# Fourier stage on operands of 128 rows: the 64-row first tile and the two-row Nyquist operand filled with zeros

## The chip, the core and the metric

The kernel runs on one core of one Trainium2 chip. The metric is the device time of one execution in microseconds; the median of three runs is compared. TensorE multiplies matrices (PE in the rows, its weight loads are PEld), VectorE (DVE), ScalarE (ACT) and GpSimd (POOL) do elementwise work, SyncE (SP) issues most of the transfers. Each engine works through its own list in order, and the lists meet at semaphores only.

## The reference

A causal-by-block attention (blocks of 64), then a block that adds the real part of a two-dimensional Fourier transform and an MLP, then a block with a low-rank mixing over the sequence and a second MLP. Batch B = 4, sequence S = 576, model width D = 512, eight heads of 64, hidden width 2048.

```python
attn_out = _attn_ref(q, k, v)                       # softmax(q k^T / 8, block mask) v
x = attn_out.transpose(0, 2, 1, 3).reshape(B, S, D)

X = np.fft.fft(np.fft.fft(x, axis=1), axis=2)       # the Fourier stage
u = x + np.real(X)
un = (u - mean(u)) / np.sqrt(var(u) + 1e-06)        # over the model width
x = u + np.maximum(un @ w_ch1, 0.0) @ w_ch2

u = x + ((x.transpose(0, 2, 1) @ U) @ V).transpose(0, 2, 1)
out = u + np.maximum(u @ w_ch1_2, 0.0) @ w_ch2_2
```

## The kernel before, in words

Four stages follow each other on TensorE: the attention, the Fourier stage, the first MLP (layer 0) and the mixing with the second MLP (layer 1). The Fourier stage lies between about 299 and 378 us.

**Layout.** The sequence of 576 is cut into NT = 5 tiles, the first of 64 rows (`tile_rows(0)` is 64) and four of 128. `x_att` holds the attention's output with a sequence tile's positions on the partitions; rows 64 to 127 of its tile 0 are set to zero once at the start (L866). The tables `cos_seq` and `sin_seq` [128, 5, 289] are built on the host from a zero array, so the rows of tile 0 past 64 are zero too. `x_flat` holds the same values as 18 tiles of 128 flattened positions by 512 columns (NF = 18, FPG = 9 for each group of two batches); SyncE moves them there (`flatten`, L593). GpSimd then folds `x_att` in place (`fold`, L704 to L722), batch by batch, the last one only once its move to `x_flat` has landed.

**The Fourier stage** runs over two groups g of two batches each. For a group TensorE does three things in this order:

- the Nyquist product (L1017): five matmuls, one for each sequence tile, with a weight of two columns (one per batch) against `cos_seq`. VectorE spreads the two rows of the result over `y_nyq` (L886 to L889, `y_nyq` is [2, 1152]); the first of these waits for the three small transfers `model`, `nyquist`, `batch_sel` (L627 to L629), counted together by `small_tables`;
- eight sequence products (L1029): for each batch and each half m of the width a cosine product into bank m and a sine product into bank 2 + m, five matmuls over the sequence tiles in each. For tile 0 both operands are cut to 64 rows. ScalarE reads the cosine results into `y_even` (L793), VectorE the sine results into `y_odd` (L902);
- nine model tiles (L1048, L1051): for each 128 flattened positions a product along the width. The even part is `y_even` half 0 by `model` part 0, then `y_nyq` by `nyquist` (two rows of contraction, L1051), then `y_even` half 1 by part 1, all into one bank; then two products of `y_odd` into another bank.

All operands are fp32, and the records show two matmul instructions for each matmul call.

**Followers of a model tile j.** VectorE adds the even bank to `x_flat` (L911, then the mirrored half L913); ScalarE copies the odd bank to `odd_copy[j % 2]` (L803), which waits for GpSimd's work on tile j - 2; VectorE subtracts the odd bank (L917) once the copy is done; GpSimd adds the mirrored copy (L750). TensorE may start tile j >= 2 only when L917 and L803 of tile j - 2 are done. GpSimd's list holds the fold of the last batch before its first L750. In group 1 VectorE also normalises the first three tiles for the MLP (L510, tiles 0 to 2) and computes their low halves (L447, tiles 4 to 6), and TensorE transposes them (L434, after tiles 3 to 5).

After the last model tile of group 1 TensorE goes on with the first MLP's up product (L405).

Of the kernel before, what the change touches and what calls it, by code (L numbers as in the profile page):

```python
# [30 lines left out]
P = 128  # L31
B, H, S, HD = 4, 8, 576, 64
# [30 lines left out]
def transform_tables():  # L63


    s, k = np.arange(S), np.arange(HALF)
    ang = 2 * np.pi * (np.outer(s, k) % S) / S
    seq = np.zeros((2, P, NT, HALF), np.float32)
    for t in range(NT):
        rows, a = tile_rows(t), tile_start(t)  # L70
        seq[0, :rows, t] = np.cos(ang[a:a + rows])
        seq[1, :rows, t] = np.sin(ang[a:a + rows])
    even, odd, d = np.arange(0, DH, 2), np.arange(1, DH, 2), np.arange(P)
    model = np.zeros((P, 4, len(even)), np.float32)
    for part, (wave, m) in enumerate(((np.cos, even), (np.cos, odd), (np.sin, odd), (np.sin, even))):
        model[:, part, :len(m)] = wave(2 * np.pi * (np.outer(d, m) % D) / D)
    model[0, 2, :len(odd)] = 1.0 - odd % 4 // 2 * 2
    nyquist = np.tile(1.0 - even % 4, (2, 1)).astype(np.float32)
    return seq, model, nyquist


def build(nc, qT, kT, v, w1a, w2a, w1b, w2b, u_mix, v_mix, seq_tab, model_tab, nyq_tab, sel_tab, out):
    with ExitStack() as ctx:
# [35 lines left out]
        y_even = sb("y_even", [P, 2, 2 * S], stack=transform)  # L119
        y_odd = sb("y_odd", [P, 2, 2 * S], stack=transform)  # L120
        odd_copy = sb("odd_copy", [P, 2, DH - 2], stack=transform)
        y_nyq = sb("y_nyq", [2, 2 * S], stack=transform)
        nyquist = sb("nyquist", [2, NEVEN], stack=transform)
        batch_sel = sb("batch_sel", [2, 2], stack=transform)
        model = sb("model", [P, 4, NEVEN], stack=transform)
        transform.close()
# [26 lines left out]
        for i in range(4, 8):  # L153
# [14 lines left out]
            sem, ("const_done", "qk_ready", "s_done", "max_done", "exp_done"))  # L168
        t_done, evA, evB, pv_done, norm_step, norm_done = map(
            sem, ("t_done", "evA", "evB", "pv_done", "norm_step", "norm_done"))  # L170
        fold_step, y_done, ev_even, ev_odd, nyq_done = map(
            sem, ("fold_step", "y_done", "ev_even", "ev_odd", "nyq_done"))
        p_done, q_done, add_step, low_step, odd_copied, u_low_done, u_high_done = map(
            sem, ("p_done", "q_done", "add_step", "low_step", "odd_copied", "u_low_done", "u_high_done"))
        w1_hi_done, w1_lo_done, w2_hi_done, w2_lo_done = map(
# [392 lines left out]
        with nc.Block() as block:  # L568
# [279 lines left out]
            def _(dve):  # L848
# [28 lines left out]
                dve_max(dve, 0, 2)  # L877
                attention_loop(dve, step)

                dve.wait_ge(small_tables, 48)  # L880
                dve.wait_ge(xf_in, XF_DMAS[B - 1])
                for g in range(B // 2):

                    dve.wait_ge(y_done, 9 * g + 1 + FREE1)
                    for b in range(2):
                        nc.vector.tensor_scalar(y_nyq[:, S * b:S * b + HALF], psum[4 + g][0:2, 0:HALF],  # L886
                                                batch_sel[:, b:b + 1], None, ALU.mult)
                        m = nc.vector.tensor_scalar(y_nyq[:, S * b + HALF:S * b + S], psum[4 + g][0:2, HALF - 2:0:-1],
                                                    batch_sel[:, b:b + 1], None, ALU.mult)  # L889
                    m.then_inc(nyq_done, 1)  # L890
                    if g:

                        dve.wait_ge(u_low_done, CT)
                        dve.wait_ge(u_high_done, CT)
                        for i in range(CT):
                            dve_stats(dve, i, i, i)

                    for b in range(2):
                        for m in range(2):
                            dve.wait_ge(y_done, 9 * g + 4 * b + 2 * m + 3 + FREE1)  # L900
                            src = psum[2 + m]
                            nc.vector.tensor_copy(y_odd[:, m, S * b:S * b + HALF], src[:, 0:HALF])  # L902
                            nc.vector.tensor_scalar(y_odd[:, m, S * b + HALF:S * b + S], src[:, HALF - 2:0:-1],
                                                    -1.0, None, ALU.mult).then_inc(ev_odd, 1)

                    for j in range(FPG):
                        n = FPG * g + j
                        even, odd = psum[4 + j % 2], psum[6 + j % 2]
                        u = x_flat[:, n, :]
                        dve.wait_ge(p_done, n + 1)  # L910
                        nc.vector.tensor_tensor(u[:, 0:DH], even[:, 0:DH], u[:, 0:DH], ALU.add  # L911
                                                ).then_inc(low_step, 1)
                        nc.vector.tensor_tensor(u[:, DH:D], even[:, DH - 2:0:-1], u[:, DH:D], ALU.add  # L913
                                                ).then_inc(add_step, 1)
                        dve.wait_ge(low_step, n + 1)
                        dve.wait_ge(odd_copied, n + 1)
                        nc.vector.tensor_tensor(u[:, 0:DH], u[:, 0:DH], odd[:, 0:DH], ALU.subtract  # L917
                                                ).then_inc(u_low_done, 1)
                        if g and j < CT:
                            dve_normed(dve, j, j, j)  # L920
                        if g and 0 <= j - CT - 1 < CT:
                            dve_in_lo(dve, j - CT - 1, 0, j - CT - 1)
# [54 lines left out]
            def _(pe):  # L977
# [30 lines left out]
                for g in range(B // 2):  # L1008

                    pe.wait_ge(fold_step, FOLD_STEPS * (2 * g + 2))  # L1010
                    mid = x_att[:, :, :, :].rearrange("p (b q) t c -> p b q t c", q=PPB)
                    if g:
                        pe.wait_ge(norm_done, NT * PAIRS)
                        pe.wait_ge(u_low_done, FPG - 1)
                    for t in range(NT):
                        rows = tile_rows(t)
                        mm = nc.tensor.matmul(psum[4 + g][0:2, 0:HALF], mid[0:rows, 2 * g:2 * g + 2, 3, t, 0],  # L1017
                                              cos_seq[0:rows, t, :], start=t == 0, stop=t == NT - 1)
                    mm.then_inc(y_done, 1)
                    for b in range(2):  # L1020
                        pe.wait_ge(fold_step, FOLD_STEPS * (2 * g + b + 1))
                        q = PPB * (2 * g + b)
                        for m in range(2):
                            for table, pair, bank, free in ((cos_seq, q + m, m, ev_even),
                                                            (sin_seq, q + 2 + m, 2 + m, ev_odd)):
                                pe.wait_ge(free, 4 * g + 2 * b + m + 1)
                                for t in range(NT):
                                    rows = tile_rows(t)
                                    mm = nc.tensor.matmul(psum[bank][:, 0:HALF], x_att[0:rows, pair, t, :],  # L1029
                                                          table[0:rows, t, :], start=t == 0, stop=t == NT - 1)  # L1030
                                mm.then_inc(y_done, 1)
                    pe.wait_ge(small_tables, 48)
                    pe.wait_ge(norm_done, NT * PAIRS)
                    pe.wait_ge(nyq_done, g + 1)

                    for j in range(FPG):
                        even, odd = psum[4 + j % 2], psum[6 + j % 2]
                        rows = slice(P * j, P * j + P)
                        if j in (0, NT - 1):
                            pe.wait_ge(ev_even, 4 * g + (4 if j else 2) + FREE)  # L1040
                            pe.wait_ge(ev_odd, 4 * g + (4 if j else 2) + FREE)
                        if j >= 2:
                            pe.wait_ge(u_low_done, FPG * g + j - 1)
                            pe.wait_ge(odd_copied, FPG * g + j - 1)

                        for dst, y, m, part, first in ((even, y_even, 0, 0, 0), (even, y_even, 1, 1, 1),
                                                       (odd, y_odd, 0, 2, 1), (odd, y_odd, 1, 3, 0)):
                            mm = nc.tensor.matmul(dst[:, first:DH:2], y[:, m, rows],  # L1048
                                                  model[:, part, 0:NEVEN - first], start=True, stop=part > 0)
                            if part == 0:  # L1050
                                nc.tensor.matmul(dst[:, 0:DH:2], y_nyq[:, rows], nyquist[:, :],  # L1051
                                                 start=False, stop=True)
                            if part % 2:
                                mm.then_inc(p_done if part == 1 else q_done, 1)
                        if g and 0 <= j - CT < CT:

                            pe_transpose_in(pe, j - CT, 0, j - CT)
# [96 lines left out]
```

## Time and profile before

| | us |
|---|---|
| median of 3 runs | 1222.24 (1220.13 to 1223.18) |
| span of the profiled execution | 1221.6 |
| TensorE busy | 1206.6 (99%) |
| VectorE busy | 444.5 (36%) |
| ScalarE busy | 498.7 (41%) |
| GpSimd busy | 696.5 (57%) |
| L1029, 160 matmuls | 46.4 |
| L1048 and L1051, 180 matmuls | 35.4 |
| L1017, 20 matmuls | 5.4 |

Busy time counts a pipelined matmul from its start to its modelled end, so neighbours overlap and a busy TensorE isn't one at its peak. The distance from one matmul's start to the next is the better measure of what one costs, and the timeline gives it. TensorE's granted clock is 0.999 over the span.

### The profile page before, as it was taken

How to read it: one execution, taken by the hardware profiler on the slowest of the kernel's cores; microseconds unless marked ns; L12 is line 12 of the kernel's file. 1: busy time of each engine (PE TensorE's matmuls, PEld its weight loads, DVE VectorE, ACT ScalarE, POOL GpSimd, SP SyncE). 2: the span in 40 equal slices, each digit the busy share in tenths (PEclk: the TensorE clock that was granted, in tenths of full speed). 3: DMA queues.
4: the chain of work that ended last, by engine and by line, in shares of the span. 5: the costliest groups of instructions: out<-in, count | busy, mean ns of one | idle time of the engine just before them, and what ended most of it. 6: DMA issues, size and time to landing. Idle time of an engine off the chain costs nothing.

```text
span 1221.6 us, 19616 instructions
## 1 busy us (share of the span) xinstructions
PE 1206.6 (99%) x6612; PEld 1040.6 (85%) x6612; DVE 444.5 (36%) x1047; ACT 498.7 (41%) x1150; POOL 696.5 (57%) x629
## 2 busy tenths in 40 slices
PE   6999999999999999999999999999999999999998
PEld 5888888887768999999999999779998999999997
DVE  5777777774435223232323221233212112121211
ACT  3454445453114433443443443344344444444432
POOL 3337657472725666565666656435665665665664
PEclk9999999999999999999999999999999999999999
DMA  5336353631101000000000013200000000000000
GB/s 167 115 113 155 122 152 105 153 114 36 48 1 43 1 1 1 1 1 1 0 0 0 0 52 131 93 1 1 27 1 1 26 1 26 0 26 0 26 1 27
DMA packets 34637, 54.08 MB, mean 44 GB/s; under 512 B 3991, under 2 KB 13209, under 8 KB 34585
## 3 DMA queue, kind: packets, MB, share of 16 engines
q1 hardware_dynamic: 34296, 51.92, 14.3%
q10 hardware_dynamic: 288, 1.48, 0.3%
q8 instruction: 31, 0.51, 0.2%
q14 instruction: 22, 0.17, 0.0%
HBM read 43.95 MB, written 4.72 MB: 40 GB/s over the span
## 4 chain that ended last, share of the span: by engine, by line
PE 99%; SPq 0%; DMA 0%; DVE 0%; POOL 0%; issue 0%; POOLq 0%
PE scores_ps L405 33%; PE bank L419 33%; PE bank L293 13%; PE bank L278 5%; PE scores_ps L254 4%; PE scores_ps L1029 4%; PE bank L1048 2%; PE scores_ps L434 1%; PE scores_ps L246 1%; PE bank L543 1%; PE scores_ps L543 1%; PE bank L1051 1%; PE scores_ps L257 0%; PE bank L1017 0%; PE bank L529 0%; DMA k_raw<-kT 0%
## 5 line engine op out<-in xcount | busy, mean ns | idle before, releaser
L459 POOL TENSOR_TENSOR w_lo<-w_raw,w_hi 128x512 fp32r<-128x512 f32 x192 | 249.2, 1298 | 265.9 <-ACT w_hi L455 265.9
L490 DVE SCALAR_TENSOR_TENSOR h_lo<-scores_ps,h_hi 128x384 fp32r<-128x384 f32 x192 | 107.1, 558 | 545.3 <-ACT h_hi L486 545.3
L468 POOL TENSOR_TENSOR w_lo<-w_raw,w_hi 128x512 fp32r<-128x512 f32 x192 | 248.0, 1292 | 42.4 <-ACT w_hi L464 41.2
L405 PE MATMUL scores_ps<-inT_hi,w_hi 128*128 128x384 f32 x768 | 260.6, 339 | 0.0
L405 PE MATMUL scores_ps<-inT_hi,w_lo 128*128 128x384 f32 x768 | 258.7, 337 | 0.0
L405 PE MATMUL scores_ps<-inT_lo,w_hi 128*128 128x384 f32 x768 | 257.8, 336 | 0.0
L419 PE MATMUL bank<-w_hi,h_lo 128*128 128x512 f32 x576 | 227.8, 396 | 0.0
L419 PE MATMUL bank<-w_lo,h_hi 128*128 128x512 f32 x576 | 227.4, 395 | 0.0
L419 PE MATMUL bank<-w_hi,h_hi 128*128 128x512 f32 x576 | 224.9, 390 | 0.0
L486 ACT ACTIVATE h_hi<-scores_ps 128x384 fp32r<-128x384 f32 x192 | 94.5, 492 | 265.1 <-PE scores_ps L405 265.1
L464 ACT ACTIVATE w_hi<-w_raw 128x512 fp32r<-128x512 f32 x192 | 121.1, 631 | 155.4 <-PE bank L419 155.4
L293 PE MATMUL bank<-v_sb,probT 128*128 128x128 f32 (+2 forms) x960 | 172.9, 304 | 0.0
L405 PEld LDWEIGHTS scores_ps<-inT_hi,w_hi 128*128 128x128 f32 x768 | 144.3, 188 | 7.2 <-issue 0.2
L405 PEld LDWEIGHTS scores_ps<-inT_lo,w_hi 128*128 128x128 f32 x768 | 144.3, 188 | 7.1 <-issue 0.2
L293 PEld LDWEIGHTS bank<-v_sb,probT 128*128 128x128 f32 (+2 forms) x960 | 126.4, 187 | 25.2 <-issue 3.5
L405 PEld LDWEIGHTS scores_ps<-inT_hi,w_lo 128*128 128x128 f32 x768 | 144.1, 188 | 0.0
L337 ACT ACTIVATE prob<-scores_ps,neg_max 128x576 f32<-128x576 f32 (+4 forms) x160 | 84.4, 527 | 134.7 <-DVE neg_max L319 134.2
L419 PEld LDWEIGHTS bank<-w_hi,h_lo 128*128 128x128 f32 x576 | 108.0, 187 | 23.2
L419 PEld LDWEIGHTS bank<-w_lo,h_hi 128*128 128x128 f32 x576 | 108.0, 188 | 18.2
L419 PEld LDWEIGHTS bank<-w_hi,h_hi 128*128 128x128 f32 x576 | 108.2, 188 | 17.2
L455 ACT ACTIVATE w_hi<-w_raw 128x512 fp32r<-128x512 f32 x192 | 119.8, 624 | 0.0
L319 DVE TENSOR_REDUCE neg_max<-scores_ps 128x1 f32<-128x576 f32 (+4 forms) x160 | 76.8, 480 | 14.9 <-PE scores_ps L246 8.7
(96 smaller groups left out, 1212.5 us busy)
## 6 DMA issues: line engine op xcount, KB each, us to landing
q_raw<-qT SPq DMA_DIRECT2D x64, 144.0 KB, 2.8
k_raw<-kT SPq DMA_DIRECT2D x64, 144.0 KB, 2.9
v_sb<-v_tiles SPq DMA_DIRECT2D x16, 320.0 KB, 2.9
w_raw<-w1a SPq DMA_DIRECT2D x16, 256.0 KB, 3.1
w_raw<-w2a SPq DMA_DIRECT2D x16, 256.0 KB, 3.5
w_raw<-w1b SPq DMA_DIRECT2D x16, 256.0 KB, 2.7
w_raw<-w2b SPq DMA_DIRECT2D x16, 256.0 KB, 3.0
out<-x_flat SPq DMA_DIRECT2D x5, 768.0 KB, 3.5
```

What stands on the lines that cost most here:

```text
L278: m = nc.tensor.transpose(probT_ps[n % 2][0:kr, P * j:P * j + rows], prob[0:rows, kk % 2, tile_start(key_tile):tile_start(key_tile) + kr], ...
L293: m = nc.tensor.matmul(attn_ps[(k // 2) % 2][0:rows, P * h:P * h + P], probT[0:kr, k % 2, key_tile, 0:rows], v_sb[0:kr, s, key_tile, :], s ...
L319: nc.vector.tensor_reduce(neg_max[0:tile_rows(t), kk:kk + 1], score_cols(kk), AXY if t == NT - 1 else AX, ALU.max, negate=True).then_inc(m ...
L337: nc.scalar.activation(dst, score_cols(kk), ACT.Exp, bias=neg_max[0:rows, kk:kk + 1], scale=1.0, accum_out=row_sum[0:rows, kk:kk + 1]).the ...
L405: m = nc.tensor.matmul(hid_ps[r][:, 0:CN], a[:, r, kd, :], b[:, parity, kd, :], start=kd == 0 and b is inT_hi and a is w1_hi, stop=kd == K ...
L419: m = nc.tensor.matmul(acc_ps[i][:, :], a[:, r, P * i:P * i + P], b[:, r, :], start=slab == 0 and b is w2_hi and a is h_hi, stop=slab == S ...
L455: nc.scalar.activation(w1_hi[:, slab % 2, :, :], w1_raw[:, slab, :, :], ACT.Copy).then_inc(w1_hi_done, 1)
L459: nc.gpsimd.tensor_tensor(w1_lo[:, slab % 2, :, :], w1_raw[:, slab, :, :], w1_hi[:, slab % 2, :, :].bitcast(F32), ALU.subtract).then_inc(w ...
L464: nc.scalar.activation(w2_hi[:, slab % 2, :], w2_raw[:, slab, :], ACT.Copy).then_inc(w2_hi_done, 1)
L468: nc.gpsimd.tensor_tensor(w2_lo[:, slab % 2, :], w2_raw[:, slab, :], w2_hi[:, slab % 2, :].bitcast(F32), ALU.subtract).then_inc(w2_lo_done, 1)
L486: nc.scalar.activation(h_hi[:, slab % 2, :], hid_ps[slab % 2][:, 0:CN], ACT.Relu).then_inc(h_hi_done, 1)
L490: nc.vector.scalar_tensor_tensor(h_lo[:, slab % 2, :], hid_ps[slab % 2][:, 0:CN], 0.0, h_hi[:, slab % 2, :].bitcast(F32), ALU.max, ALU.sub ...
```

## The change

The two-row operands `y_nyq` and `nyquist` become 128 rows. The host fills `nyquist`'s other rows with zeros, and its transfer grows from 1 KB to 128 rows of 516 bytes. VectorE sets the whole of `y_nyq` to zero after the attention (a new semaphore, `nyq_cleared`, orders that before the writes to its first two rows). In L1017 and L1029 the operands of tile 0 are no longer cut to 64 rows; what they now read besides is zero already. The matmuls' number, their columns and their order stay as they are.

```diff
-    nyquist = np.tile(1.0 - even % 4, (2, 1)).astype(np.float32)
+    nyquist = np.zeros((P, len(even)), np.float32)
+    nyquist[0:2] = 1.0 - even % 4
...
-        y_nyq = sb("y_nyq", [2, 2 * S], stack=transform)
-        nyquist = sb("nyquist", [2, NEVEN], stack=transform)
+        y_nyq = sb("y_nyq", [P, 2 * S], stack=transform)
+        nyquist = sb("nyquist", [P, NEVEN], stack=transform)
...
                 attention_loop(dve, step)
 
+                nc.vector.memset(y_nyq[:, :], 0.0).then_inc(nyq_cleared, 1)
+                dve.wait_ge(nyq_cleared, 1)
                 dve.wait_ge(small_tables, 48)
                 dve.wait_ge(xf_in, XF_DMAS[B - 1])
...
-                        nc.vector.tensor_scalar(y_nyq[:, S * b:S * b + HALF], psum[4 + g][0:2, 0:HALF],
+                        nc.vector.tensor_scalar(y_nyq[0:2, S * b:S * b + HALF], psum[4 + g][0:2, 0:HALF],
...
-                        rows = tile_rows(t)
-                        mm = nc.tensor.matmul(psum[4 + g][0:2, 0:HALF], mid[0:rows, 2 * g:2 * g + 2, 3, t, 0],
-                                              cos_seq[0:rows, t, :], start=t == 0, stop=t == NT - 1)
+                        mm = nc.tensor.matmul(psum[4 + g][0:2, 0:HALF], mid[:, 2 * g:2 * g + 2, 3, t, 0],
+                                              cos_seq[:, t, :], start=t == 0, stop=t == NT - 1)
...
-                                    rows = tile_rows(t)
-                                    mm = nc.tensor.matmul(psum[bank][:, 0:HALF], x_att[0:rows, pair, t, :],
-                                                          table[0:rows, t, :], start=t == 0, stop=t == NT - 1)
+                                    mm = nc.tensor.matmul(psum[bank][:, 0:HALF], x_att[:, pair, t, :],
+                                                          table[:, t, :], start=t == 0, stop=t == NT - 1)
```

## Rows read from the trace of the kernel before

**Rows 1.** Windows: stretch, length, busy PE, PEld, DVE, ACT, POOL; clock; DMA.

```profile
324.45:338.07 13.62, 13.62 (x92) 11.31 (x90) 10.61 (x27) 3.07 (x8) 6.68 (x13) 1.00 0.00 1
338.07:340.69 2.62, 2.62 (x11) 0.68 (x11) 0.84 (x3) 1.94 (x4) 0.73 (x1) 1.00 0.01 3
340.69:363.23 22.54, 22.54 (x82) 14.01 (x82) 6.55 (x16) 2.85 (x8) 6.07 (x9) 1.00 0.00 1
363.23:377.99 14.76, 14.76 (x104) 12.57 (x102) 13.55 (x33) 4.86 (x11) 5.55 (x8) 1.00 0.00 0
```

**Rows 2.** Timeline (start, length, engine, line, shapes, count): TensorE, one sequence product.

```profile
301.57 0.41 PE L1017 MATMUL bank<-cos_seq,x_att 128*2 128x289 f32 x1
301.91 0.51 PE L1029 MATMUL scores_ps<-cos_seq,x_att 64*128 64x289 f32 x1
...
302.59 0.51 PE L1029 MATMUL scores_ps<-cos_seq,x_att 128*128 128x289 f32 x1
302.94 0.41 PE L1029 MATMUL scores_ps<-cos_seq,x_att 128*128 128x289 f32 x1
...
304.40 0.41 PE L1029 MATMUL scores_ps<-cos_seq,x_att 128*128 128x289 f32 x1
304.74 0.51 PE L1029 MATMUL scores_ps<-sin_seq,x_att 64*128 64x289 f32 x1
```

**Rows 3.** Timeline: TensorE, model tile 1 of group 0 and the next one's start.

```profile
325.95 0.39 PE L1048 MATMUL bank<-model,y_even 128*128 128x129 f32 x2
326.27 0.48 PE L1051 MATMUL bank<-nyquist,y_nyq 2*128 2x129 f32 x2
...
327.00 0.61 PE L1048 MATMUL bank<-model,y_odd 128*128 128x128 f32 x4
327.45 0.39 PE L1048 MATMUL bank<-model,y_even 128*128 128x129 f32 x2
```

**Rows 4.** Timeline: the last fold's ends on GpSimd, and the followers of model tiles.

```profile
306.76 1.26 POOL L704 TENSOR_TENSOR fold_tmp<-x_att 128x508 f32<-128x508 f32 x1 [23.14 <-DMA x_flat<-x_att]
...
325.50 0.10 POOL L737 MEMSET minus_half<- 128x1 f32 x1
...
326.77 0.73 POOL L750 TENSOR_TENSOR x_flat<-odd_copy,x_flat 128x255 f32<-128x255 f32 x1 [1.16 <-ACT odd_copy L803]
...
327.21 0.43 DVE L911 TENSOR_TENSOR x_flat<-bank,x_flat 128x257 f32<-128x257 f32 x1
...
327.65 0.38 ACT L803 ACTIVATE odd_copy<-bank 128x255 f32<-128x255 f32 x1 [1.06 <-PE bank L1048]
...
328.14 0.42 DVE L917 TENSOR_TENSOR x_flat<-x_flat,bank 128x257 f32<-128x257 f32 x1 [0.18 <-ACT odd_copy L803]
```

**Rows 5.** Timeline: TensorE woken by another engine, at the kernel's start.

```profile
10.10 1.88 POOL L679 TENSOR_TENSOR k_lo<-k_raw,k_hi 128x576 fp32r<-128x576 f32 x1 [1.54 <-DVE q_split L327]
...
12.12 0.58 PE L254 MATMUL scores_ps<-k_hi,q_split 128*128 128x288 f32 x1 [2.08 <-POOL k_lo L679]
```

**Rows 6.** Timeline: VectorE's first Nyquist step, with its wait.

```profile
311.26 0.51 DVE L886 TENSOR_SCALAR y_nyq<-bank,batch_sel 2x289 f32<-2x289 f32 x1 [11.57 <-DMA batch_sel<-sel_tab]
```

**Rows 7.** Groups by line: VectorE's memset (total, then mean ns).

```profile
L866 DVE MEMSET x_att<- 64x2048 f32 x1 | 1.8, 1765 | 1.2 <-PEq L980 1.2
```

**Rows 8.** Instructions of x_flat, 296 to 330 us: its five transfers from issue to landing.

```profile
DMA to landing us min/median/max: 2.9/3.1/3.4
```

**Rows 9.** Timeline: VectorE in the model tiles of group 1.

```profile
366.39 0.41 DVE L911 TENSOR_TENSOR x_flat<-bank,x_flat 128x257 f32<-128x257 f32 x1
...
367.38 0.83 DVE L510 TENSOR_SCALAR mlp_in<-x_flat,moments,rstd 128x512 f32<-128x512 f32 x1
...
368.14 0.41 DVE L911 TENSOR_TENSOR x_flat<-bank,x_flat 128x257 f32<-128x257 f32 x1
...
372.21 0.68 DVE L447 TENSOR_TENSOR inT_lo<-scores_ps,inT_hi 128x512 fp32r<-128x512 f32 x1
...
372.87 0.43 DVE L911 TENSOR_TENSOR x_flat<-bank,x_flat 128x257 f32<-128x257 f32 x1
```

More of the change, by code:

```diff
@@ L170, in build @@
             sem, ("t_done", "evA", "evB", "pv_done", "norm_step", "norm_done"))
-        fold_step, y_done, ev_even, ev_odd, nyq_done = map(
-            sem, ("fold_step", "y_done", "ev_even", "ev_odd", "nyq_done"))
+        fold_step, y_done, ev_even, ev_odd, nyq_done, nyq_cleared = map(
+            sem, ("fold_step", "y_done", "ev_even", "ev_odd", "nyq_done", "nyq_cleared"))
         p_done, q_done, add_step, low_step, odd_copied, u_low_done, u_high_done = map(
@@ L885, in _ @@
                     for b in range(2):
-                        nc.vector.tensor_scalar(y_nyq[:, S * b:S * b + HALF], psum[4 + g][0:2, 0:HALF],
+                        nc.vector.tensor_scalar(y_nyq[0:2, S * b:S * b + HALF], psum[4 + g][0:2, 0:HALF],
                                                 batch_sel[:, b:b + 1], None, ALU.mult)
-                        m = nc.vector.tensor_scalar(y_nyq[:, S * b + HALF:S * b + S], psum[4 + g][0:2, HALF - 2:0:-1],
+                        m = nc.vector.tensor_scalar(y_nyq[0:2, S * b + HALF:S * b + S], psum[4 + g][0:2, HALF - 2:0:-1],
                                                     batch_sel[:, b:b + 1], None, ALU.mult)
```

## The prediction, made before the changed kernel ran

> **What bounds the kernel now.** I read the windows by stage first. In the four stretches of the Fourier stage shown, TensorE is busy for the whole length [rows 1], so it sets the pace and the other engines follow. But busy time hides what a matmul costs, so I went to the timeline and read distances between starts. Within a sequence product six 128-row matmuls go from 302.94 to 304.40, 0.243 us each. The two 64-row ones ahead take 302.59 - 301.91 = 0.68 us instead of 0.49, the first 128-row one after them takes 0.35, and the last before the next 64-row one 0.34 [rows 2]. So 64 rows aren't cheaper than 128, and each change between the two heights costs about 0.2 us: 0.1 more than a step before the first matmul of the new height, 0.1 more after it. My reading is that the first 0.1 is the array running empty, and the second a weight load that could not run under the matmul before. A whole product takes 304.74 - 301.91 = 2.83 us where ten steady ones would take 2.43: 0.40 us lost. In a model tile the four odd matmuls take 327.45 - 327.00 = 0.45, 0.1125 each; ten of these are 1.125, but the tile takes 327.45 - 325.95 = 1.50. The two-row product in its middle brings 0.375 us with its two changes of height [rows 3].
>
> That it is the height, and not a new bank, a new accumulation or a semaphore, follows from where the losses lie: inside an accumulation into one bank, and on both sides of the low operand only. From the odd bank of one tile to the even bank of the next nothing is lost.
>
> **Part 1, changes of height removed.** No matmul is added and none gets longer: the 64-row and 128-row ones have the same 289 columns, and the steady 0.243 is that of 128 rows. On TensorE alone: 16 sequence products by 0.40 = 6.4; 18 model tiles by 0.375 = 6.75; two Nyquist products of 2.62 [rows 1] against 2.43, 0.19 each. Of that 0.19 I take back 0.1: the step out of L1017 changes the columns of the weight (2 to 128) as well as the rows and takes 0.34 [rows 2], and no row here shows the columns alone; the bounds are 0 and 0.19, and I take the middle. TensorE's sum is 6.4 + 6.75 + 0.2 = 13.35, say 13.4 us. The Trainium skill, "TensorEngine Tiling (Array Packing)", section Key Properties, says that changing the tiling mode drains the engine; if weights of two columns are a mode of their own, the whole 0.19 would stay and the sum would be 13.2.
>
> **What is late next.** 13.4 us isn't the answer, since the followers have to keep up. I follow each stretch.
>
> *Group 0 to model tile 4.* The sequence products start at 301.91 [rows 2], 0.1 earlier with the change, and TensorE would reach model tile 0 at 301.8 + 8 x 2.43 = 321.3, not 324.45 [rows 1]. But GpSimd starts the last batch's fold at 306.76, when the move to `x_flat` has landed, and is free at 325.60 [rows 4]; the change doesn't touch that. Its first L750 then runs 325.61 to 326.34 (0.73), and only then may ScalarE copy tile 2's odd bank (0.38, to 326.72). VectorE's L917 follows the copy by 0.11 (328.14 against 327.65 + 0.38) and takes 0.42, to 327.25 [rows 4]. TensorE's model tile 4 waits for that; a woken matmul started 0.14 after its releaser (12.12 against 11.98) [rows 5], so 327.39. Before, tile 4 started at 324.45 + 4 x 1.50 = 330.45. Gain 3.06; the rest of what TensorE saved by then, some 1.5 us, becomes a wait ahead of tile 4, a kind of gap that this stage doesn't have now.
>
> *Tiles 4 to 8.* Now a chain through two tiles paces: start of tile j to ScalarE's copy, 327.65 - 325.95 = 1.70 less the 0.375, 1.32; copy 0.38; 0.11; L917 0.42; wake 0.14; then tile j + 2 starts. 2.37 for two tiles, 1.185 each, a little over TensorE's own 1.125. Four of these and TensorE's last tile are 4 x 1.185 + 1.125 = 5.87. Before: 338.07 - 330.45 = 7.62. Gain 1.75.
>
> *Group 1, sequence products.* TensorE paces (VectorE and ScalarE are busy 6.55 and 2.85 of 22.54 us [rows 1]). Gain 0.1 + 8 x 0.40 = 3.3.
>
> *Group 1, model tiles.* Counted from the first matmul: L911 of tile 0 at 1.0 (327.21 - 325.95 = 1.26 in group 0 [rows 3, 4], less 0.375, and 0.1 for the last `y_odd` read ahead of it); its odd copy is done at 1.32 + 0.38, L917 follows at 1.81, L510 at 2.13, L911 of tile 1 at 2.90 (L510 takes 0.76 of VectorE, 368.14 - 367.38). From here VectorE works without a gap: 1.75 a tile with L510 (368.14 - 366.39) [rows 9], as it does already. L911 of tile 3 at 6.40; its three steps are 0.99 (367.38 - 366.39), with a wait 1.03: tile 4 at 7.43. Tiles 4 to 6 have L447 (0.66, 372.87 - 372.21): 0.99 + 0.66 = 1.65 each [rows 9], where TensorE took 1.50 and 0.42 for four transposes ((14.76 - 9 x 1.50) / 3 [rows 1]). L917 of tile 6 at 7.43 + 2 x 1.65 + 0.66 = 11.39, done 11.81, tile 8 starts on TensorE at 11.95, and the MLP at 11.95 + 1.125 = 13.08 instead of 14.76 [rows 1]. Gain 1.68.
>
> Sum: 3.06 + 1.75 + 3.3 + 1.68 = 9.8 us. Behind it TensorE paces both MLPs and the rest moves up as a whole.
>
> **Part 2, the clearing of `y_nyq`.** One memset of 1152 columns on VectorE. The memset in the trace took 1765 ns for 2048 columns [rows 7], so 1.0 us. VectorE stands idle for 11.57 us before its first Nyquist step at 311.26 [rows 6], so it and its wait cost nothing; queued behind are only that step and what follows. Without this cover it would cost 1.0 us in a place with 1.4 us of slack (next part).
>
> **Part 3, the larger `nyquist`.** 64 KB in 128 rows of 516 bytes on SyncE's queue, with `batch_sel` behind it, which now ends VectorE's wait at 311.26. Bounds: nothing, or a whole landing of a transfer in small pieces, 3.4 us at most for the moves to `x_flat` [rows 8]. I take 0.5: it streams behind others that are in flight. Who is late then: VectorE's four Nyquist steps (0.51 at most each [rows 6]) and first sine read (two steps, as L911's 0.43 [rows 4]) take some 2.9 us and free a bank for the sixth sequence product at 314.1. With the faster products that one would start at 301.8 + 5 x 2.43 = 314.0, almost at the same time; so a delay moves model tile 0 by as much. Tile 0 may be late until tile 2's odd bank meets GpSimd's 326.34: it needs two tiles of 1.185 and 1.32 more, so 322.65 instead of 321.3, 1.4 us of slack. 0.5 costs nothing; 3.4 would cost 2.0.
>
> **The rivals.**
>
> *A, the followers keep up.* If GpSimd's fold and VectorE cost less than these rows say, TensorE's 13.4 us all appear: 1208.8. Against it: the fold's end is fixed by a transfer that the change doesn't touch, and VectorE is already without gaps in three tiles of group 1. Chance 0.08.
>
> *B, only half of a change of height goes.* If only the empty run (0.1) goes and the weight load stays exposed, a product gains 0.2 and a tile 0.19. Tile 4 of group 0 is still released by GpSimd (3.06); the two-tile chain becomes 1.28 a tile, and the last tile 1.32, so 7.62 - 6.44 = 1.2; the products gain 1.65; in group 1 TensorE paces tiles 4 to 6 at 1.75, about 0.9 in all. 6.8 us: 1215.4. Against it: consecutive 128-row matmuls keep 0.243 with weights loaded in between. The Trainium skill, "TensorE: Matmul & The Clock Gate", Part 3, section The mechanism, has the rule that would make this so: a weight load overlaps a running matmul only when the row group differs, or when it goes to the background buffer. The trace speaks for the buffer between equal heights. Chance 0.07.
>
> *C, the change doesn't do what it says.* The loss comes from something that stays (the operand's place, the accumulation): no change, 1222. Against it: the places of the losses, above. Chance 0.03.
>
> *D, slower.* The transfer of `nyquist` lands late and VectorE with `y_nyq` becomes the bound. From 1.4 us of delay on every further one counts, so it is slower from 1.4 + 9.8 = 11.2 us on, a landing at 322.5 or later; at 15 us the time would be 1226. Against it: 3.4 us for the nearest transfers [rows 8]. Chance 0.02.
>
> **How the numbers follow.** The forecast has 0.80. Its 9.8 us come off the profiled span of 1221.6, to 1211.8; the median of the runs lies 0.6 above that span, so 1222.24 - 9.8 = 1212.4. Its own bounds: the wake of 0.14 taken as 0.05 or 0.35 gives +0.4 and -0.9; the L1017 term 0.1 either way; the transfer up to 2.0 lost: 1211.9 to 1215.4, and the three runs of before scatter from -2.1 to +0.9 about their median. With A below and B above, 1208.5 to 1216.0. A measurement can tell 0.3% (3.7 us) from no change. Faster by more: forecast, A and B, 0.95. Within: C, 0.03. Slower: D, 0.02.
>
> **What would show it.** In the changed trace: steps of 0.243 throughout a sequence product and products of 2.43 us; model tiles whose matmuls stand 0.11 apart; a wait of TensorE ahead of model tile 4 of group 0, with GpSimd's first L750 right at its fold's end near 325.6; tiles of some 1.19 behind it; VectorE without gaps in group 1's tiles 1 to 6; L405 near 368.2 instead of 377.99. It would be wrong if the fold ended earlier or later, if the MLP behind didn't move up as a whole, or if the wait ahead of tile 4 brought the clock down from 1.00 [rows 1].

## The result, and the profile after

The changed kernel takes 1213.66 us (median of four runs, 1211.69 to 1214.02), against 1222.71 for the kernel before in the same number of runs: a ratio of 0.9927, 95% interval 0.9915 to 0.9938. That is 9.05 us less; 9.8 were forecast, and the time lies inside the range.

The windows view of the changed kernel over the same four stretches (model tiles of group 0, Nyquist product, sequence products, model tiles of group 1; length, then busy time of PE, PEld, DVE, ACT, POOL):

```profile
318.88:331.16 12.28, 10.89 (x91) 10.32 (x89) 9.81 (x27) 3.06 (x8) 9.14 (x18) 1.00 0.01 1
331.16:333.70 2.54, 2.54 (x12) 0.77 (x11) 0.84 (x3) 1.94 (x4) 0.82 (x2) 1.00 0.01 3
333.70:353.32 19.62, 19.62 (x81) 15.26 (x81) 6.55 (x16) 2.85 (x8) 6.06 (x9) 1.00 0.00 1
353.32:366.29 12.97, 12.30 (x104) 11.58 (x102) 12.49 (x32) 4.86 (x11) 5.06 (x7) 1.00 0.00 0
```

Against [rows 1] the sequence products of group 1 fall from 22.54 to 19.62 and the model tiles of group 1 from 14.76 to 12.97. In the model tiles TensorE is no longer busy throughout: 10.89 of 12.28 and 12.30 of 12.97. The whole stage, from the first L1017 to the first matmul of the MLP, takes 366.29 - 296.63 = 69.66 us where it took 378.0 - 299.3 = 78.70: 9.04 less, as the medians differ by 9.05. From the stage's end to the span's end both kernels take 843.6 us, so the MLPs moved up as a whole. (The two spans differ by 11.7 us, since the attention ahead took 296.63 in one profiled execution and 299.29 in the other. Over the eleven profiled kernels the stage began between 296.6 and 299.4 without following any edit, so I compare stage lengths from here on.)

The timeline of TensorE in a sequence product, then in model tile 1 of group 0 (starts, lengths, shapes):

```profile
299.16 2.71 PE L1030 MATMUL scores_ps<-cos_seq,x_att 128*128 128x289 f32 x10
301.71 2.60 PE L1030 MATMUL scores_ps<-sin_seq,x_att 128*128 128x289 f32 x10
304.15 2.60 PE L1030 MATMUL scores_ps<-cos_seq,x_att 128*128 128x289 f32 x10
...
320.00 0.39 PE L1049 MATMUL bank<-model,y_even 128*128 128x129 f32 x2
320.22 0.39 PE L1052 MATMUL bank<-nyquist,y_nyq 128*128 128x129 f32 x2
320.44 0.39 PE L1049 MATMUL bank<-model,y_even 128*128 128x128 f32 x2
320.67 0.61 PE L1049 MATMUL bank<-model,y_odd 128*128 128x128 f32 x4
```

A product goes from 2.83 [rows 2] to 304.15 - 301.71 = 2.44, and the pairs of a model tile stand 0.22 apart all through, where [rows 3] has 0.32, 0.73 and 0.45 for two, four and four matmuls. The first product behind L1017 keeps 2.55.

What is late next, in the timeline of GpSimd, ScalarE, VectorE and TensorE around model tile 4 of group 0:

```profile
322.94 0.10 POOL L738 MEMSET minus_half<- 128x1 f32 x1
323.13 0.72 POOL L751 TENSOR_TENSOR x_flat<-odd_copy,x_flat 128x255 f32<-128x255 f32 x1
...
323.94 0.38 ACT L804 ACTIVATE odd_copy<-bank 128x255 f32<-128x255 f32 x1 [2.25 <-POOL x_flat L751]
...
324.43 0.42 DVE L920 TENSOR_TENSOR x_flat<-x_flat,bank 128x257 f32<-128x257 f32 x1 [1.47 <-ACT odd_copy L804]
...
325.11 0.46 PE L1049 MATMUL bank<-model,y_even 128*128 128x129 f32 x2 [1.39 <-ACT odd_copy L804]
```

GpSimd ends the fold and starts its first L751 at once; ScalarE's copy for tile 2, VectorE's subtraction and TensorE's tile 4 follow one upon the other. TensorE's 1.39 us is a wait that the kernel before doesn't have. The view puts it down to ScalarE; by the program tile 4 waits for tile 2's copy, done at 324.32, and for tile 2's L920, done at 324.85, so L920 is the later of the two. The view of TensorE's waits has:

```profile
PE scores_ps L255 <- POOL k_lo L680: 10.7, 2, 8.8
PE bank L1049 <- ACT odd_copy L804: 1.4, 1, 1.4
PE bank L279 <- ACT prob L338: 0.4, 1, 0.4
PE scores_ps L435 <- DVE inT_lo L448: 0.3, 1, 0.3
PE bank L1049 <- DVE x_flat L920: 0.2, 1, 0.2
```

Here the second, fourth and fifth lie in the Fourier stage, all in the model tiles.

### The profile page after: what moved, and what is told of

It is laid out like the page before. It is cut to its first block, busy times and chain, and to the rows that moved or that the text cites. A ratio compares the mean times of both kernels' runs of the same rounds, so it can differ in the third digit from the quotient of the medians.

```text
span 1209.9 us, 19618 instructions
## 1 busy us (share of the span) xinstructions
PE 1193.0 (99%) x6612; PEld 1039.3 (86%) x6612; DVE 446.3 (37%) x1048; ACT 498.3 (41%) x1150; POOL 695.7 (57%) x629
## 4 chain that ended last, share of the span: by engine, by line
PE 96%; POOL 2%; DVE 1%; SPq 1%; DMA 1%; issue 0%; ACT 0%; POOLq 0%; DVEq 0%; ACTq 0%
PE scores_ps L406 33%; PE bank L420 33%; PE bank L294 13%; PE bank L279 5%; PE scores_ps L255 4%; PE scores_ps L1030 2%; PE scores_ps L435 1%; PE scores_ps L247 1%; PE bank L544 1%; PE bank L1049 1%; PE scores_ps L544 1%; POOL fold_tmp L705 1%; POOL x_att L707 1%; PE scores_ps L258 0%; PE bank L530 0%
```

## The experiments

Theory: each change of height between neighbouring matmuls costs TensorE some 0.2 us; the change removes them, and part of the gain is taken back in group 0 by GpSimd's fold and behind it by the chain through two model tiles. Rivals: the loss had another cause and stays, or all of TensorE's savings appear. The table has each kernel's parts of the stage, from starts in its timeline (us; N the Nyquist product, Y the eight sequence products, M the nine model tiles, for each group). e3, the two e6 and e7 were run once each (1213.15, 1217.18, 1211.88 and 1213.37 us; e7 on another chip than the other experiments), so they are read by the stage alone:

| kernel | N | Y | M | N | Y | M | stage |
|---|---|---|---|---|---|---|---|
| before | 2.62 | 22.54 | 13.62 | 2.62 | 22.54 | 14.76 | 78.70 |
| after | 2.53 | 19.72 | 12.28 | 2.54 | 19.62 | 12.97 | 69.66 |
| e1_seq_only | 2.54 | 19.62 | 13.96 | 2.53 | 19.62 | 14.76 | 73.03 |
| e2_nyq_only | 2.62 | 22.53 | 10.99 | 2.62 | 22.53 | 12.97 | 74.26 |
| e3_wide_nyq | 2.49 | 19.52 | 12.03 | 2.56 | 19.51 | 12.97 | 69.08 |
| e4_fold_split | 2.54 | 22.90 | 10.98 | 2.53 | 19.63 | 12.96 | 71.54 |
| e6_nyq64 | 2.53 | 20.09 | 13.75 | 2.53 | 19.62 | 14.78 | 73.30 |
| e6_nyq96 | 2.54 | 19.62 | 12.59 | 2.53 | 19.63 | 12.96 | 69.87 |
| e7_late_tables | 2.53 | 21.03 | 10.99 | 2.53 | 19.63 | 12.96 | 69.67 |
| e8_fold_late | 2.53 | 19.81 | 11.01 | 2.53 | 19.62 | 12.97 | 68.47 |
| e9_fold_late_wide | 2.49 | 19.51 | 10.92 | 2.55 | 19.52 | 12.96 | 67.95 |

### One part at a time: e1_seq_only, e2_nyq_only

The first takes from the change only its last two hunks, the uncut operands of L1017 and L1029; the second takes all but these two.

```diff
 # e1_seq_only, against before
...
-                                    mm = nc.tensor.matmul(psum[bank][:, 0:HALF], x_att[0:rows, pair, t, :],
-                                                          table[0:rows, t, :], start=t == 0, stop=t == NT - 1)
+                                    mm = nc.tensor.matmul(psum[bank][:, 0:HALF], x_att[:, pair, t, :],
+                                                          table[:, t, :], start=t == 0, stop=t == NT - 1)
```

> Only the sequence products and the Nyquist product get full height; the Nyquist operand of the model tiles keeps two rows. The stage from the first L1017 matmul to the first matmul of the MLP took 78.70 us before and 69.66 in the changed kernel. Theory (each change of height costs TensorE some 0.2 us, and GpSimd's fold holds model tile 4 of group 0): products of 2.44 us, model tiles still 1.50; the stage shortens by 6.1 us to 72.6, the time to about 1216.5. Rival (the loss comes from something that stays, such as the accumulation of the first tile): products stay at 2.83 and the stage at 78.7. Rival (TensorE's savings add up freely): 6.6 less, 72.1.

> Only the Nyquist operand of the model tiles gets 128 rows; tile 0 of the sequence products is cut to 64 rows as before. Theory: products stay at 2.83, model tiles of group 0 fall from 1.50 to about 1.19, paced by the chain through VectorE's L917 of two tiles before, and not to TensorE's 1.125; GpSimd's fold holds nearly nothing, since tile 0 is as late as before. The stage shortens by 4.1 us to 74.6, the time to about 1218.6. With the first part alone 6.1 and both together 9.0, the two parts should overlap by about 1.2 us. Rival (TensorE's savings add up freely): 6.75 less, 71.95, and the two parts alone add up to 13.

Measured: stages of 73.03 and 74.26, so 5.67 and 4.44 less than before (6.1 and 4.1 expected); times of 1217.16 (ratio 0.9953, 0.9935 to 0.9971) and 1218.0 (0.9962, 0.9948 to 0.9976). Each part works at its own place, which ends rival C of the prediction. In e1 the products fall to 2.44 and the model tiles of group 1 stay at 14.76; in e2 it is the other way round, with M at 10.99 in group 0. Timeline of TensorE in e1, a product and a model tile with the next one's start:

```profile
303.65 2.60 PE L1027 MATMUL scores_ps<-sin_seq,x_att 128*128 128x289 f32 x10
306.09 2.60 PE L1027 MATMUL scores_ps<-cos_seq,x_att 128*128 128x289 f32 x10
...
320.73 0.39 PE L1046 MATMUL bank<-model,y_even 128*128 128x129 f32 x2
322.23 0.39 PE L1046 MATMUL bank<-model,y_even 128*128 128x129 f32 x2
```

TensorE's savings don't add up freely: alone the parts are worth 10.1 together, both at once 9.04. Of the 1.07 between, 0.95 lies in M of group 0, where GpSimd's fold holds tile 4: both parts together leave it 1.29 longer than e2 (12.28 against 10.99), of which e1 alone has 0.34 already (13.96 against 13.62). The other 0.1 is a sixth product that takes 0.1 longer (Y of 19.72 against 19.62): VectorE frees its bank only just before it starts.

### Which heights count: e6_nyq64, e6_nyq96

```diff
 # e6_nyq64, against after (e6_nyq96 has 96)
-                                nc.tensor.matmul(dst[:, 0:DH:2], y_nyq[:, rows], nyquist[:, :],
+                                nc.tensor.matmul(dst[:, 0:DH:2], y_nyq[0:64, rows], nyquist[0:64, :],
```

> The changed kernel, with the Nyquist operand of the model tiles cut to 64 rows at the matmul (the same memory, the same zeros). Theory (the loss comes from a change between operands of different height): the model tiles are back at 1.50 us each, the stage at about 73.0 as with the sequence products alone. Rival (the loss came from the two rows, or from where the operand lies): the stage stays at 69.7.

> The same cut to 96 rows. Theory (the array has few heights, and what is above 64 rows runs as the full one): tiles without loss, the stage at 69.7. Rival (any operand of another height costs): tiles of 1.50, the stage at 73.0.

Measured: 73.30 and 69.87. The timeline of TensorE, in e6_nyq64 (a tile and the next one's start):

```profile
358.55 0.39 PE L1049 MATMUL bank<-model,y_even 128*128 128x129 f32 x2
358.86 0.49 PE L1052 MATMUL bank<-nyquist,y_nyq 64*128 64x129 f32 x2
359.28 0.49 PE L1049 MATMUL bank<-model,y_even 128*128 128x128 f32 x2
359.60 0.61 PE L1049 MATMUL bank<-model,y_odd 128*128 128x128 f32 x4
360.05 0.39 PE L1049 MATMUL bank<-model,y_even 128*128 128x129 f32 x2
```

and in e6_nyq96:

```profile
353.52 0.39 PE L1049 MATMUL bank<-model,y_even 128*128 128x129 f32 x2
353.74 0.39 PE L1052 MATMUL bank<-nyquist,y_nyq 96*128 96x129 f32 x2
353.96 0.39 PE L1049 MATMUL bank<-model,y_even 128*128 128x128 f32 x2
354.19 0.61 PE L1049 MATMUL bank<-model,y_odd 128*128 128x128 f32 x4
354.63 0.39 PE L1049 MATMUL bank<-model,y_even 128*128 128x129 f32 x2
```

With 64 rows the tile is back at 1.50 us, as with two rows [rows 3]; with 96 it takes 1.11, as with 128. So neither the two rows nor the operand's place made the loss. What costs is the change between 128 rows and 64 or 2; 96 rows behave as 128. The weight loads of the Nyquist operand, first in e6_nyq96 and then in e6_nyq64 with the load behind it, show a part of this:

```profile
353.63 0.30 PEld L1052 LDWEIGHTS bank<-nyquist,y_nyq 96*128 96x128 f32 x2
...
358.86 0.29 PEld L1052 LDWEIGHTS bank<-nyquist,y_nyq 64*128 64x128 f32 x2
359.28 0.30 PEld L1049 LDWEIGHTS bank<-model,y_even 128*128 128x128 f32 x2
```

With 96 rows the load starts 0.11 us ahead of its matmul (353.74), under the one before; with 64 rows it starts with its matmul (358.86), and so does the load back to 128 rows (359.28). The stage of 73.30 is 0.3 longer than that of e1, whose model tiles lose the same: VectorE's Nyquist steps started only 12.63 us into the stage, and the sixth product waited for them (Y of 20.09 against 19.62), of which 0.2 came back in the model tiles. The Trainium skill, "TensorEngine Tiling (Array Packing)", section Available Configurations, lists row tiles of 32, 64 and 128 only, and the trace agrees with that: 96 isn't a height of its own.

### GpSimd's fold: e4_fold_split, e8_fold_late

Both move one of the three parts of the last batch's fold to VectorE, six steps that GpSimd leaves out. The first takes sequence tiles 2 and 3 (508 elements a step) and puts them ahead of VectorE's Nyquist steps.

```diff
 # e4_fold_split, VectorE's list, against after (temporary in y_odd, its own semaphore)
+                dve.wait_ge(xf_in, XF_DMAS[B - 1])
...
+                    nc.vector.tensor_tensor(tmp, low_x, high_x, ALU.subtract).then_inc(dve_fold, 1)
...
+                    nc.vector.tensor_tensor(low_x, low_x, high_x, ALU.add).then_inc(dve_fold, 1)
...
+                    nc.vector.tensor_copy(x[:, difference, tiles, 1:P], tmp).then_inc(dve_fold, 1)
...
                 dve.wait_ge(small_tables, 48)
```

> The changed kernel, with the middle third of the last batch's fold (sequence tiles 2 and 3) moved from GpSimd to VectorE, which is idle there. Theory (GpSimd's fold holds model tile 4 of group 0): GpSimd is free some 6.7 us earlier, the wait of 1.39 us ahead of tile 4 goes, tile 4 starts at the pace of about 1.2 us a tile, and the stage shortens from 69.66 by 1.2 us to 68.5. Rival (the wait has another cause, or the two engines slow each other so much in SBUF that nothing is gained): the stage stays at 69.7 or gets longer, with the wait ahead of tile 4 still there.

Measured: 71.54, slower than the changed kernel; 1216.22 us (0.9943 of before, 0.9923 to 0.9963). The wait ahead of tile 4 is gone, M of group 0 is 10.98, and yet the stage is longer: a new wait of 3.00 us stands in the products. Timeline of VectorE, GpSimd and TensorE there:

```profile
306.96 0.69 DVE L893 TENSOR_TENSOR y_odd<-x_att 128x508 f32<-128x508 f32 x1 [5.98 <-issue]
307.68 1.63 DVE L895 TENSOR_TENSOR x_att<-x_att 128x508 f32<-128x508 f32 x1
...
314.82 0.51 DVE L905 TENSOR_SCALAR y_nyq<-bank,batch_sel 2x289 f32<-2x289 f32 x1
...
307.10 1.66 POOL L705 TENSOR_TENSOR fold_tmp<-x_att 128x508 f32<-128x508 f32 x1 [23.41 <-DMA x_flat<-x_att]
308.84 1.59 POOL L707 TENSOR_TENSOR x_att<-x_att 128x508 f32<-128x508 f32 x1
...
317.38 2.71 PE L1048 MATMUL scores_ps<-sin_seq,x_att 128*128 128x289 f32 x10 [3.00 <-DVE y_odd L922]
```

VectorE's six steps lasted from 306.96 to 314.8, 7.8 us where the expectation has some 6.7 for GpSimd, and GpSimd's beside them took 1.6 us instead of 1.26 [rows 4]. The Nyquist steps started at 314.82, 15.45 into the stage instead of 12.26, and the sixth product's bank came free late. So the first half of the theory holds, and the edit lost by what stood behind it in VectorE's list. The second version takes sequence tile 4 (254 elements a step, so it is smaller too) and stands behind the Nyquist steps and the first two sine reads, where VectorE waits anyway:

```diff
 # e8_fold_late, VectorE's list, against after (temporary in odd_copy, ScalarE waits for it)
                     for b in range(2):
+                        if b and not g:
...
+                                low_x, high_x = x[:, low, NT - 1, 1:P], x[:, high, NT - 1, P - 1:0:-1]
...
+                                nc.vector.tensor_tensor(tmp, low_x, high_x, ALU.subtract).then_inc(dve_fold, 1)
...
```

> The changed kernel, with the last third of the last batch's fold (sequence tile 4, six steps, some 4.2 us of GpSimd) moved to VectorE, this time behind its Nyquist steps and its first two sine reads, where it waits for 2 us in the changed kernel. In the first split VectorE's fold ran ahead of the Nyquist steps and made these late by 6 us, so the sixth sequence product waited 3.0. Theory (GpSimd's fold is what holds model tile 4 of group 0 in the changed kernel): no wait at the sixth product, GpSimd free by some 3 us earlier, the wait of 1.39 us ahead of tile 4 goes, the stage falls from 69.66 by 1.2 to 68.4, the time by 1.2 against the changed kernel, to about 1212.5. Rival (the wait has another cause): 69.7 and 1213.7, with the wait still there.

Measured: 68.47 (68.4 expected) and 1212.09 us (0.9918 of before, 0.99 to 0.9936). (The first split made the Nyquist steps 3.2 us late, 15.45 against 12.26, and not the 6 us of this expectation.) Timeline of GpSimd and TensorE in e8_fold_late, the fold's end and tile 4:

```profile
321.17 0.10 POOL L741 MEMSET minus_half<- 128x1 f32 x1
322.73 0.73 POOL L754 TENSOR_TENSOR x_flat<-odd_copy,x_flat 128x255 f32<-128x255 f32 x1 [1.46 <-ACT odd_copy L808]
...
325.73 0.46 PE L1069 MATMUL bank<-model,y_even 128*128 128x129 f32 x2
```

GpSimd is done early and waits for ScalarE now, and tile 4 starts 27.29 into the stage instead of 28.48. GpSimd's fold was the hold. The sixth product still waited, against the expectation (Y of 19.81 against 19.62 without a wait). Against the changed kernel the time is 1.6 us less, of which the stage shows 1.2; the rest is within the scatter of the changed kernel's runs.

### The columns of the Nyquist weight: e3_wide_nyq, e9_fold_late_wide

```diff
 # e3_wide_nyq, against after
-                        mm = nc.tensor.matmul(psum[4 + g][0:2, 0:HALF], mid[:, 2 * g:2 * g + 2, 3, t, 0],
+                        mm = nc.tensor.matmul(psum[4 + g][0:HD + 1, 0:HALF],
+                                              flat[:, first + P * t:first + P * t + PPB * NT * P + 1:PPB * NT * P // HD],
...
```

> The changed kernel, with the weight of the Nyquist product widened from 2 columns to 65 (the columns between are other values of the attention's output, and only rows 0 and 64 of the result are used, which become rows 0 and 64 of the Nyquist operand). Theory (a change of the weight's columns from 128 to 2 and back costs TensorE as much as a change of height): L1017 falls from 2.54 to 2.44 us, the first sequence product behind it from 2.54 to 2.44, the last model tile ahead of it from 1.31 to some 1.2; the stage shortens by 0.3 to 0.5 us. Rival (those tenths are semaphore waits at the stage's borders): L1017 and its neighbours keep 2.54, 2.54 and 1.31.

> The same together with the Nyquist weight of 65 columns. Alone that one shortened the stage from 69.66 to 69.08, of which some 0.1 was a sixth product that didn't wait. Theory: with the hold by GpSimd gone the tenths ahead of tile 4 count too, the stage comes to 67.9, the time to about 1212.0. Rival (the two don't add up, since another chain takes over): 68.4.

Measured: 69.08 and 67.95 (1211.77 us, 0.9917 of before, 0.9899 to 0.9935). In e3 the neighbours fell as expected. Timeline of TensorE, the last model tile and L1017 of group 1 and the product behind it:

```profile
331.52 0.49 PE L1050 MATMUL bank<-model,y_even 128*128 128x129 f32 x2
...
332.74 2.73 PE L1019 MATMUL bank<-cos_seq,x_att 128*65 128x289 f32 x10
335.30 2.60 PE L1031 MATMUL scores_ps<-cos_seq,x_att 128*128 128x289 f32 x10
337.74 2.60 PE L1031 MATMUL scores_ps<-sin_seq,x_att 128*128 128x289 f32 x10
```

The tile takes 1.22 instead of 1.31, the product 2.44 instead of 2.54; L1017 itself takes 2.49 in group 0 and 2.56 in group 1, against my expectation of 2.44. Its last step did fall, from 0.34 (333.36 to 333.70 in the changed kernel) to 0.25 (335.05 to 335.30), but what is left for its other nine rose from 2.20 to 2.31. A tenth ahead of L1017 and a tenth behind it go with the narrow weight, then; the edit changes the step between the weight's columns too (from 2560 elements to 40), and no run takes the two apart. e9 shows that these tenths count once the fold is out of the way: its stage is 0.52 shorter than that of e8, some 0.3 of it these and 0.2 a sixth product that no longer waits. e9 is 10.75 us faster than before in the stage and the fastest of these kernels, though its time can't be told from that of e8.

### A late transfer: e7_late_tables

```diff
                 sp.dma_start(nyquist[:, :], nyq_tab).then_inc(small_tables, 16)
+                for n in range(2):
+                    sp.dma_start(y_odd[:, n, 0:4 * NEVEN].rearrange("p (a c) -> p a c", a=4), model_tab).then_inc(small_tables, 16)
                 sp.dma_start(batch_sel[:, :], sel_tab).then_inc(small_tables, 16)
...
```

> The changed kernel, with two more transfers of 258 KB (copies of the model table into memory that nothing reads until it is overwritten) between the Nyquist operand and the last of the small transfers, so that VectorE's Nyquist steps start later. In the changed kernel they start 12.26 us into the stage. Theory (tile 4 of group 0 is held by GpSimd, so a late landing has some 1.4 us of slack and beyond it counts fully): with a delay of d the sixth sequence product waits d, the wait of 1.39 us ahead of tile 4 shrinks to nothing, and the stage is 69.66 + (d - 1.4); for a d of 3 us 71.3. Rival (a late landing counts from the first tenth): 69.66 + d, 72.7 for 3 us. Rival (it is hidden altogether): 69.7.

Measured: with half a megabyte more the Nyquist steps started only 1.32 us later (13.58 into the stage), so the delay stayed inside the slack. Timeline of TensorE, the sixth product:

```profile
315.04 2.71 PE L1032 MATMUL scores_ps<-sin_seq,x_att 128*128 128x289 f32 x10 [1.14 <-DVE y_odd L908]
```

The products became 1.31 longer (21.03) and the model tiles of group 0 1.29 shorter (10.99), since tile 4 starts where it did, 28.49 us into the stage against 28.48, now without the long wait ahead of it; the stage is 69.67 against 69.66. The slack is there, at least 1.3 us of the 1.4. What a delay beyond it costs this run doesn't show; in e4, where the fold's hold was gone, 3.2 us of delay made the products 3.2 longer.

## Why the prediction was right, point by point

- **The mechanism.** Right: e1, e2 and e6 show the loss at the changes of height, and each place gives back what its own rows had lost. Of the two parts of my reading e6's rows show the load that doesn't run under the matmul before; that the other tenth is the array running empty stays a reading. Rival B, half of the loss staying, is out: products are at 2.44, tiles at 1.12. The rule beside it, from the Trainium skill, "TensorE: Matmul & The Clock Gate", Part 3, section The mechanism, that a load overlaps a running matmul only when the row group differs, doesn't hold back the loads between operands of equal height here: in e6_nyq96 they start 0.11 us ahead of their matmuls.
- **Group 0 up to tile 4: 3.06 forecast, 2.68 measured.** Right on who holds it. GpSimd's first L751 came 26.50 into the stage instead of 26.32, ScalarE's copy started 0.09 behind its end where I had nothing, and TensorE's tile 4 started 0.26 behind L920's end instead of the 0.14 of [rows 5]. That 0.26 doesn't hang on the fold: tile 4 has it in e2 and e8 too, while tiles 6 and 8 start 0.06 behind theirs. Tile 4 is the one of these that also waits for the second batch's reads (`ev_even`, `ev_odd`), done by then; why it takes longer stays open.
- **Tiles 4 to 8: 1.75 forecast, 1.57 measured.** The four tiles take (329.85 - 325.11) / 4 = 1.185 each (the two starts are from the changed kernel's timeline). That is the forecast to the last digit, but by luck: tiles 6 and 8 start 0.06 behind L920 and not 0.14, and from the start of tiles 4 and 6 to ScalarE's copy it takes 1.39 and 1.42, not 1.32. The step that failed is the end: the last tile before L1017 takes 1.31, not 1.125. Half of that is L1017's two columns (1.22 in e3); the other half is the tile's own first pair, which takes 0.33 instead of 0.22 after its wait.
- **Group 1, products: 3.3 forecast, 3.00 measured.** The same term has 0.1 of it: I had kept 0.1 for the change of columns inside L1017, which is what stayed (2.54), but the first product behind it pays another 0.1 (2.54 too). Another 0.1 was in the rows of before: the eight products took 22.54 [rows 1], 3.1 more than eight of 2.43, not 8 x 0.40 = 3.2, since the last of them has no low operand behind it. The rest is the steady product of 2.44, not 2.43. The change of columns, which I had weighed as 0.1, is 0.1 at the entry and 0.2 at the exit. The rule that I set beside this term, from the Trainium skill, "TensorEngine Tiling (Array Packing)", section Key Properties, that a change of tiling mode drains the engine, fits it: what stood before L1017 and behind it went when the weight got 65 columns.
- **Group 1, model tiles: 1.68 forecast, 1.79 measured.** VectorE sets the pace of tiles 1 to 5 without a gap, as forecast; it needed 1.60 for a tile with L448 where I had 1.65. A wait of 0.3 us before the third transposes, for L448 of the bank's last user, was not forecast, and TensorE hadn't all of it to spare: the transposes make tile 6 late, VectorE's L920 of tile 6 then waits 0.16 us for ScalarE's copy, and tile 8 starts 0.06 behind that L920.
- **The memset: 1.0 forecast, 1.02 measured, hidden.** VectorE then still waited 10.66 us for the small transfers.
- **The larger transfer: 0.5 forecast.** Nothing can be told from the scatter: the Nyquist steps start 11.97 and 12.04 us into the stage with the small operand (before, e1), and 10.75 to 12.63 with the large one (e2, e3, e6, e8, e9, after). At 12.26 in the changed kernel the sixth product took 0.09 us more, inside the slack that e7 shows.

Summed: 2.68 + 1.57 + 3.00 + 1.79 = 9.04 us instead of 9.8. The 0.8 too much is 0.4 for the hold's end, 0.2 for the change of columns ahead of L1017 and behind it, 0.1 for the eighth product counted too high, 0.1 for the first pair of the last tile, and small terms of either sign.

## What to carry to other kernels

Read matmuls by the distance between their starts, not by busy time: an operand of 64 rows, or of 2, between operands of 128 saves nothing and costs some two tenths of a microsecond on each side (in fp32; no other type was run), so fill it with zeros where memory and the zeros are free. Then follow the engines behind, since a stage that runs faster on TensorE meets waits that it never had; here a fold on GpSimd took back some 1 of 10.1 us, and moving one of its three parts returned 1.2. A piece of work moved to an idle engine must stand behind what others wait for from that engine: one part of the fold ahead of the Nyquist steps lost 1.9 us of the stage, a smaller one behind them gained 1.2.

## What the runs showed of the hardware that I had not expected

A weight of two columns between weights of 128 costs TensorE nearly what a low operand does (0.09 ahead, 0.1 in its last step and 0.1 behind, against 0.375 [rows 3]), while one of 65 columns costs nothing at its exit (2.44 against 2.54 us for the product behind). VectorE's additions beside GpSimd's on the same memory were far slower than the number of elements lets one think: in e8_fold_late, beside GpSimd, one of 254 elements took 1.37 us, in e4_fold_split one of 508 took 1.63, while GpSimd's own went from 1.26 to 1.33 in the one and to 1.6 in the other.

```profile
314.76 1.37 DVE L916 TENSOR_TENSOR x_att<-x_att 128x254 f32<-128x254 f32 x1
318.27 1.37 DVE L916 TENSOR_TENSOR x_att<-x_att 128x254 f32<-128x254 f32 x1
...
314.53 1.32 POOL L710 TENSOR_TENSOR x_att<-x_att 128x508 f32<-128x508 f32 x1
318.03 1.33 POOL L710 TENSOR_TENSOR x_att<-x_att 128x508 f32<-128x508 f32 x1
```

The rows point at the neighbour and not at the reversed second operand: in e4_fold_split the subtraction at 306.96, with a reversed operand and 508 elements, started 0.14 us ahead of GpSimd's step and took 0.69, while that step then took 1.66; and the two additions above end 0.28 us behind the GpSimd step that was running when they began. No run was made for it.
